# Attention, routed experts and feed-forward: the routing's logits spread over the attention's second half, routing and experts in one program part, and unread matmuls in the routing's waits

### What is the reference?

```python
def _attn_ref(q, k, v, tau):                 # q, k, v: (4, 8, 576, 64)
    scores = (1.0 / np.sqrt(q.shape[-1])) * np.matmul(q, k.transpose(0, 1, 3, 2))
    thresh = np.max(scores, axis=-1, keepdims=True) - tau
    scores = np.where(scores >= thresh, scores, -1000000000.0)
    attn = np.exp(scores - np.max(scores, axis=-1, keepdims=True))
    attn = attn / (np.sum(attn, axis=-1, keepdims=True) + 1e-09)
    return np.matmul(attn, v)

def _moe_ref(x, expert_emb, tau, w1, w2):    # x: (2304, 512), 8 experts, w1: (8, 512, 1024)
    xn = x / (np.linalg.norm(x, axis=-1, keepdims=True) + 1e-06)
    en = expert_emb / (np.linalg.norm(expert_emb, axis=-1, keepdims=True) + 1e-06)
    logits = xn @ en.T / tau
    expert_idx = np.argmax(logits, axis=1)
    probs = np.exp(logits - logits.max(-1, keepdims=True))
    probs /= probs.sum(-1, keepdims=True) + 1e-09
    gate_w = probs[np.arange(N), expert_idx]
    for e in range(E):
        mask = expert_idx == e
        out[mask] = gate_w[mask, None] * (np.maximum(x[mask] @ w1[e], 0.0) @ w2[e])
    return out

def _moe2_ref(x, w_gate, w_val, w_out):      # w_gate, w_val: (512, 1536)
    g = x @ w_gate
    return (g * (1.0 / (1.0 + np.exp(-g))) * (x @ w_val)) @ w_out

def reference(**kwargs):
    x = attn_out.transpose(0, 2, 1, 3).reshape(B * S, H * D)     # 2304 tokens x 512
    return _moe2_ref(x=_moe_ref(x=x, **moe_kwargs), **moe2_kwargs)
```

### Which lines change?

- The logits are made in 20 units of up to four 128x128 blocks. The first batch half (9 token tiles) takes one unit for each tile; the second half takes units over two tiles and two chunks of features, then units over one chunk, as its heads come ready. 17 of them are placed behind steps 1, 4 and 7 of pairs 10 to 15; three follow the last step. The partial logits of the second half are added by VectorE.
- The last pair's values are scaled as they leave PSUM, and the rows of the second half are stored in two parts.
- The routing becomes a part of the experts' block, with its buffers in a spare region. The loads of the second expert's weights are all issued there.
- TensorE gets 6, 20 and 14 matmuls whose result nobody reads: ahead of the ranks, ahead of the inverse and ahead of the first expert's transposes.

```diff
+LAST = STEPS - TILES
+
+
+def logit_units():
+
+
+
+    units = [(((t, t + 1), range(KC)), (10 + t // 3, 1 + 3 * (t % 3))) for t in range(TILES)]
+    units += [(((TILES + 2 * n, min(TILES + 2 * n + 2, 2 * TILES)), range(0, 2)), (13 + n // 3, 1 + 3 * (n % 3)))
+              for n in range(5)]
+    thirds = ((0, 4), (4, 8), (8, 9))
+    units += [(((TILES + a, TILES + b), range(2, 3)), (15, 1 + 3 * n)) for n, (a, b) in enumerate(thirds)]
+    units += [(((TILES + a, TILES + b), range(3, 4)), None) for a, b in ((0, 4), (5, 9), (4, 5))]
+    return units
+
+
+LOGIT_UNITS = logit_units()
+HEADS_4_5 = TILES + 7
 
 
 def unit_order():
 
-    order, token_tiles = [], list(range(2 * TILES))
+    behind = {at: n for n, (_, at) in enumerate(LOGIT_UNITS) if at}
+    order = []
     for g in range(STEPS):
         order.append((STEP, g))
-        if g >= STEPS - 3:
-            order.append((LOGITS, token_tiles.pop(0)))
-    return order + [(LOGITS, t) for t in token_tiles]
+        if (g // TILES, g % TILES) in behind:
+            order.append((LOGITS, behind[g // TILES, g % TILES]))
+    return order + [(LOGITS, n) for n, (_, at) in enumerate(LOGIT_UNITS) if not at]
 
 
 UNITS = unit_order()
...
-            sp.wait_ge(s_x_last, 1)
-            sp.dma_start(x_rows.rearrange("(t p) f -> p t f", p=128)[:, TILES:2 * TILES, :],
-                         x_sb[:, TILES:2 * TILES, :]).then_inc(s_xrows, 16)
+            sp.wait_ge(s_o_sb, behind(STEPS - 1))
+            sp.dma_start(x_rows.rearrange("(t p) f -> p t f", p=128)[:, TILES:2 * TILES, early:FEAT],
+                         x_sb[:, TILES:2 * TILES, early:FEAT]).then_inc(s_xrows, 16)
...
-            def tokens_t(u, t):
+            def tokens_t(u, n):
+                (first, end), chunks = LOGIT_UNITS[n][0]
                 pe.wait_ge(s_pt_sb, u - 2)
-                pe.wait_ge(s_x, HEADS if t < TILES else PAIRS - 1)
-                if t >= TILES:
-                    pe.wait_ge(s_x_last, 1)
+                pe.wait_ge(s_x, HEADS if first < TILES else HEADS + 2 * chunks[-1] + 1 + (chunks[-1] < KC - 1))
+                if first >= TILES and chunks[-1] == KC - 1:
+                    pe.wait_ge(s_o_sb, behind(LAST + (8 if first == TILES + 4 else end - TILES - 1 - (first > TILES))))
                 dst = scores[u % 3][:].rearrange("p a c -> p (a c)")
-                for c in range(KC):
-                    last = nc.tensor.transpose(dst[:, 128 * c:128 * (c + 1)], x_sb[:, t, 128 * c:128 * (c + 1)], ident[:])
+                for b, (t, c) in enumerate((t, c) for t in range(first, end) for c in chunks):
+                    last = nc.tensor.transpose(dst[:, 128 * b:128 * (b + 1)], x_sb[:, t, 128 * c:128 * (c + 1)], ident[:])
                 last.then_inc(s_pt, 1)
 
...
-            def logits(u):
+            def logits(u, n):
+                (first, end), chunks = LOGIT_UNITS[n][0]
                 pe.wait_ge(s_pt_sb, u + 1)
                 pe.wait_ge(s_o_sb, u - 1)
-                for c in range(KC):
-                    last = nc.tensor.matmul(o_ps[u % 2][:, 0:EXPERTS], prob_t[:, u % 3, 128 * c:128 * (c + 1)],
-                                            emb_t[:, c, :], start=(c == 0), stop=(c == KC - 1))
+                b = 0
+                for t in range(first, end):
+                    dst = o_ps[u % 2][:, EXPERTS * (t - first):EXPERTS * (t - first + 1)]
+                    for c in chunks:
+                        last = nc.tensor.matmul(dst, prob_t[:, u % 3, 128 * b:128 * (b + 1)], emb_t[:, c, :],
+                                                start=(c == chunks[0]), stop=(c == chunks[-1]))
+                        b += 1
...
-            def logits_out(u, t):
+            def logits_out(u, n):
+                (first, end), chunks = LOGIT_UNITS[n][0]
                 act.wait_ge(s_o, u + 1)
-                nc.scalar.activation(logit[:, t, :], o_ps[u % 2][:, 0:EXPERTS], ACT.Copy).then_inc(s_o_sb, 1)
+                if first < TILES:
+                    dst = logit[:, first:end, :]
+                else:
+                    dst = part[:, max(0, chunks[-1] - 1), first - TILES:end - TILES, :]
+                nc.scalar.activation(dst.rearrange("p t e -> p (t e)"), o_ps[u % 2][:, 0:EXPERTS * (end - first)],
+                                     ACT.Copy).then_inc(s_o_sb, 1)
+
+            def last_values_out(u, g):
+                t = g - LAST
+                tile, cols, inv = TILES + row_tile(t), slice(FEAT - D, FEAT), row_inv[:, 1, t:t + 1]
+                act.wait_ge(s_last_inv, 2 * t + 2)
+                if t < 8:
+                    last = nc.scalar.activation(x_sb[:, tile, cols], o_ps[u % 2][:, 0:D], ACT.Copy, scale=inv)
+                else:
+                    for side in range(2):
+                        rows = slice(TAIL * side, TAIL * (side + 1))
+                        last = nc.scalar.activation(x_sb[rows, tile, cols],
+                                                    o_ps[u % 2][rows, V_COLS * side:V_COLS * side + D], ACT.Copy,
+                                                    scale=inv[rows, :])
+                last.then_inc(s_o_sb, 1)
...
+            def last_sum_inv(g):
+                t, u = g - LAST, UNIT_OF[STEP, g]
+                dve.wait_ge(s_o, behind(g))
+                if t == 0:
+                    dve.wait_ge(s_x, PAIRS - 2)
+                if t < 8:
+                    last = V.tensor_scalar(row_sum[:, 1, t:t + 1], o_ps[u % 2][:, D:D + 1], 1e-9, None, ALU.add)
+                else:
+                    for side in range(2):
+                        rows = slice(TAIL * side, TAIL * (side + 1))
+                        last = V.tensor_scalar(row_sum[rows, 1, t:t + 1],
+                                               o_ps[u % 2][rows, V_COLS * side + D:V_COLS * side + D + 1],
+                                               1e-9, None, ALU.add)
+                last.then_inc(s_last_inv, 1)
+                dve.wait_ge(s_last_inv, 2 * t + 1)
+                V.reciprocal(row_inv[:, 1, t:t + 1], row_sum[:, 1, t:t + 1]).then_inc(s_last_inv, 1)
...
+                if g - 2 >= LAST:
+                    last_sum_inv(g - 2)
+            last_sum_inv(STEPS - 2)
+            last_sum_inv(STEPS - 1)
+            dve.wait_ge(s_o_sb, UNIT_OF[LOGITS, HEADS_4_5] + 1)
+            V.tensor_tensor(part[:, 0, :, :], part[:, 0, :, :], part[:, 1, :, :], ALU.add).then_inc(s_part, 1)
+            dve.wait_ge(s_part, 1)
+            dve.wait_ge(s_o_sb, len(UNITS))
+            V.tensor_tensor(logit[:, TILES:2 * TILES, :], part[:, 0, :, :], part[:, 2, :, :], ALU.add)
...
-def routing(nc, weights, slot_rows, x_rows, w1, w2, logit, squares, norm, best, consts, s_xrows, pos, token_of, slot_tab):
-
-
-
-
-    with ExitStack() as ctx:
+class Routing:
+
+
+    def __init__(self, nc, ctx, weights):
+        T, E = TOK_TILES, EXPERTS
+        at = [weights.spare]
...
+WARM = (6, 20, 14)
...
-            for c in range(2, CHUNKS):
+            for c in range(CHUNKS):
                 load_chunk(sp, weights, stage[c], expert_chunk(w1, w2, 1, c), c)
...
-            for i in range(2, ROWS_AHEAD):
+            nc.gpsimd.memset(r.onehot_b[:, T, :], 0.0).then_inc(s_pad, 1)
+            pool.wait_ge(s_xrows, 48)
+            pool.wait_ge(s_tok, 1)
+            for i in range(ROWS_AHEAD):
                 slot_rows.load(nc, i)
             for i in range(SURE_SLOTS):
                 turn(i)
...
+            def keep_warm(n):
+                w = weights.ring[0][:, 0, 0, :]
+                for _ in range(n):
+                    nc.tensor.matmul(yp[:], w[:, 0:128], w[:, 0:PSUM_BANK], start=True, stop=True)
+
+            keep_warm(WARM[0])
+            pe.wait_ge(s_pad, 1)
+            pe.wait_ge(s_oh, 1)
+            nc.tensor.matmul(r.rank_ps[:], consts.below_b[:], r.onehot_b[:], start=True, stop=False)
+            for d in range(1, T + 1):
+                last = nc.tensor.matmul(r.rank_ps[:, d:T + 1, :], consts.ones_b[:], r.onehot_b[:, 0:T + 1 - d, :],
+                                        start=False, stop=(d == T))
+            last.then_inc(s_rank, 1)
+            keep_warm(WARM[1])
+            pe.wait_ge(s_row, 1)
+            for t in range(T):
+                last = nc.tensor.matmul(r.inv[:], r.row_b[:, t, :], r.token_b[:, t, :, :], start=(t == 0), stop=(t == T - 1))
+            last.then_inc(s_inv, 1)
+            keep_warm(WARM[2])
             rows_t(0, 0, 16)
+            pe.wait_ge(s_tab, 1)
             hidden(0)
             rows_t(1, 1, 16)
...
+            for t in range(TILES, T):
+                if t > TILES:
+                    act.wait_ge(s_sq, t - TILES)
+                nc.scalar.activation(r.sq[:], x_sb[:, t, :], ACT.Square, accum_out=squares[:, t:t + 1]).then_inc(s_sq, 1)
+            act.wait_ge(s_sq, TILES)
+            nc.scalar.activation(norm[:], squares[:], ACT.Sqrt).then_inc(s_norm, 1)
             rows_hi(0)
             relu(0)
             rows_hi(1)
+            act.wait_ge(s_tab, 1)
```

(202 more changed lines are left out.)

15 lines of the change are left out of this document (3 added, 12 removed).

### Where does the old version spend its time?

One profiled execution on the slowest core, in us unless ns is written; L12 is line 12 of the kernel. 1 busy time (PEld: TensorE's weight loads), 2 busy tenths in 40 slices (PEclk: granted clock), 3 DMA queues, 4 the chain that ended last, 5 costly groups with the idle time before them and its releaser, 6 DMA issues. The chain is left out here.

```text
span 1208.6 us, 19211 instructions
## 1 busy us (share of the span) xinstructions
PE 1138.5 (94%) x6797; PEld 1048.8 (87%) x6798; DVE 542.6 (45%) x892; ACT 506.1 (42%) x896; POOL 244.3 (20%) x185
## 2 busy tenths in 40 slices
PE   5999999999999769999999948999999999999997
PEld 4999999999989757888888837999999999999996
DVE  4677777777750246366334334232322322323221
ACT  4677777888753426255334423122221211212211
POOL 1433445364300011112111120303030030100000
PEclk9999999999985579999999978999999999999999
DMA  4122332452002136356345232101010010000000
GB/s 158 58 92 98 129 100 95 150 180 69 2 1 79 70 126 217 137 197 229 114 172 191 70 109 86 53 1 53 1 37 17 2 53 1 27 1 1 27 1 26
DMA packets 34528, 97.50 MB, mean 81 GB/s; under 512 B 2952, under 2 KB 2952, under 8 KB 34448
## 3 DMA queue, kind: packets, MB, share of 16 engines
q1 hardware_dynamic: 27712, 74.88, 17.9%
q0 software_dynamic: 6560, 21.50, 5.3%
q10 hardware_dynamic: 176, 0.02, 0.0%
HBM read 79.61 MB, written 16.78 MB: 80 GB/s over the span
## 5 line engine op out<-in xcount | busy, mean ns | idle before, releaser
L340 PE MATMUL o_ps<-v_in,prob_t 128*128 128x66 f32 (+1 forms) x1440 | 185.7, 278 | 0.0
L340 PEld LDWEIGHTS o_ps<-v_in,prob_t 128*128 128x128 f32 x1440 | 180.5, 199 | 0.0
L1362 DVE TENSOR_TENSOR act_in<-gp,sig 128x384 f32<-128x384 f32 x72 | 40.1, 557 | 277.9 <-ACT sig L1308 277.9
L391 ACT ACTIVATE prob_t<-scores 128x640 f32<-128x640 f32 (+1 forms) x162 | 112.9, 697 | 102.6 <-PE scores L314 88.5
L1308 ACT ACTIVATE sig<-gp 128x384 f32<-128x384 f32 x72 | 35.4, 491 | 282.1 <-PE vp L1253 282.1
L487 DVE TENSOR_REDUCE neg_max<-scores 128x1 f32<-128x576 f32 x144 | 109.0, 757 | 96.8 <-PE scores L304 96.6
L499 DVE SCALAR_TENSOR_TENSOR prob<-scores,thresh,expo 128x576 f32<-128x576 f32 x144 | 116.4, 808 | 2.8 <-ACT expo L384 2.8
L314 PE MATMUL scores<-ident,prob 128*128 128x128 f32 x720 | 106.6, 280 | 4.7 <-DVE prob L499 4.7
L304 PE MATMUL scores<-kt_hi,qt 128*128 128x288 f32 x320 | 105.2, 345 | 5.0 <-DVE kt_lo L549 3.0
L384 ACT ACTIVATE expo<-scores,neg_max 128x576 f32<-128x576 f32 x144 | 107.5, 747 | 3.8 <-DVE neg_max L487 3.8
L1253 PE MATMUL gp<-f_xt_hi,w_hi 128*128 128x384 f32 x288 | 99.9, 347 | 1.5 <-DVE f_xt_lo L1351 1.4
(11 more groups left out here) (192 smaller groups left out, 2158.0 us busy)
## 6 DMA issues: line engine op xcount, KB each, us to landing
stage<-in_moe_w SPq DMA_DIRECT2D x18, 1024.0 KB, 5.7
stage_more<-in_moe_w SPq DMA_DIRECT2D x14, 1024.0 KB, 7.6
q_raw<-in_q SPq DMA_DIRECT2D x16, 640.0 KB, 5.3
k_raw<-in_k SPq DMA_DIRECT2D x16, 576.0 KB, 4.0
ys<-y_out POOLq DMA_DIRECT2D x21, 256.0 KB, 2.4
v_in<-in_v SPq DMA_DIRECT2D x16, 330.0 KB, 3.1
x_rows<-x_sb SPq DMA_DIRECT2D x2, 2304.0 KB, 8.4
stage<-in_moe_w_val SPq DMA_DIRECT2D x3, 1024.0 KB, 5.7
```

The lines of the kernel that those rows point to most:

```text
L340: last = nc.tensor.matmul(dst, prob_t[:, u % 3, 128 * c:128 * (c + 1)], src, start=(c == 0), stop=(c == KEY_CHUNKS - 1))
L391: nc.scalar.activation(prob_t[:, u % 3, 0:cols], scores[u % 3][:].rearrange("p a c -> p (a c)")[:, 0:cols], ACT.Copy).then_inc(s_pt_sb, 1)
L1362: nc.vector.tensor_tensor(act_in[:], gp[f % 2][:, 0:GT], sig[:], ALU.mult).then_inc(s_c, 1)
```

### How long did it take before?

| | |
|---|---|
| time, median of 3 runs | 1203.71 us (1200.86 to 1206.81) |
| the profiled execution | time 1210.39 us, span 1208.6 us |
| mean granted TensorE clock | 0.952 of full speed |
| TensorE matmul busy | 1138.5 us (94%) |
| VectorE, ScalarE, GpSimd busy | 542.6 us (45%), 506.1 us (42%), 244.3 us (20%) |

### What was expected?

The prediction took TensorE to bound the attention until its last steps. Waits 27, low clock 94, VectorE's additions 1, less 5 given back, sum to 117 us more, so 1320 us, range 1200 to 1345.

### What happened to the run time?

New time over old: 1.0301, so slower.

| | before | after |
|---|---|---|
| time, median of 10 runs each | 1204.89 us (1200.86 to 1210.78) | 1240.06 us (1236.68 to 1249.99) |
| ratio, after to before | | 1.0301, 95% interval 1.0267 to 1.0334 |
| the profiled execution | time 1210.39 us, span 1208.6 us | time 1248.78 us, span 1246.8 us |
| matmul busy | 1138.5 us | 1153.6 us |
| mean granted clock | 0.952 | 0.952 |

The change made the kernel 35 us slower.

The account below looks back on a forecast made before the run.

Parts of the forecast that it names:

- The waits: Logits units between attention steps: two TensorE waits of 1.82 us exist, 15 more are added, 27 us.
- The clock: Attention from pair 10 on: the first added wait drops the clock lastingly; some 52 steps go from 2.3 to 4.1 us, 94 us.
- the logits' price: Logits moved from the tail into the attention: same price at the low clock, 1.09 + 1.71 us for four blocks, change 0.
- the rival forecast: Attention: clock stays 2.4 GHz through short waits, logits cost 22 us less, about 1204 us; faster 0.12, same 0.12.
- VectorE's additions: Logits of the second batch half: VectorE's two additions of partial logits cost 1 us.
- One program part and the unread matmuls: Routing and experts' start: gathers started sooner and a warm TensorE at the experts' first transposes give back about 5 us.

### Why was the prediction wrong in size and right in direction?

The prediction was 1320 us with a range of 1200 to 1345, slower by 116 us; measured were 1240.06 us, slower by 35 us, a ratio of 1.0301 (1.0267 to 1.0334).

**The main cause: VectorE's order makes TensorE wait at each logits unit that stands between two steps.** The change spreads 17 small units of TensorE work, which make the routing's logits, between the attention's steps. VectorE takes the maximum of step g+1 before it masks step g. With a unit in between, TensorE issues the scores of step g+1 only just ahead of the transposes of step g, so a maximum (0.76 us) and a mask (0.81 us), with the threshold between them, stand open: 1.82 us. The changed kernel has 17 such places. From the scores of step 92 (of 144) to the routing, the stretch meant in all that follows, TensorE's idle time went from 4.8 to 39.8 us. With one edit to the changed kernel, the mask ahead of the maximum at those 17 places, the kernel took 1197.17 us, 0.9992 of the time before (0.9941 to 1.0043): the whole loss was gone. With that order left as it was and 14 of the 17 units moved behind the last step instead, it took 1206.79 us, 1.0029 (0.9999 to 1.0059).

**The waits: right, a little short.** The prediction counted 15 more waits of 1.82 us, 27 us. Measured were 17 of about 1.82 us, 12 of about 0.48 us and one of 0.22 us, 37.1 us together, against 3.9 us before; TensorE's idle time in the stretch grew by 35.0 us in all. The short kind was not foreseen: it stands at the step whose turn has neither scores nor a product with the values to hide the mask, only the small logits products.

**The clock: this is the step that failed.** The prediction let the first wait drop the clock for good, so that 52 steps took 4.1 instead of 2.3 us each: 94 us. The first wait did drop it, but not for good. In the profiled execution the clock fell at about 231.6, 241.8, 279.4, 313.5, 337.4, 412.5 and 426.2 us, so at 7 of the 17 long waits, inside the wait or within 2 us behind it; 3 of the others came while it was low already. It rose again, mostly in 3 to 7 us; only the falls at 337.4 and 426.2 us lasted long, 38 and 24 us. In sum it was low for 82 us of this stretch against 61 us before, and TensorE's busy time in it grew by 10.8 us. That is the measured size of the term of 94 us, with the logits' price, which had been set to 0, in it; and this execution had a lower clock than most, so it is rather an upper end. What the clock cost at all, and not only against before, is a second question: with 7 unread matmuls in each long wait the low clock shrank to 20 us and the kernel took 1228.17 us instead of 1240.06, 1.0197 (1.015 to 1.0243) of the time before. So the clock cost about 12 us that filling could give back, and the rest of the loss was the waits themselves.

The error lay in what a single case can carry. The kernel before shows a low pace from 13 to 36 us at the start, and a low clock from 352.9 to 438 us. The prediction read the first as the time that this mix of work needs to bring the clock back. It read that from the pace, 21 matmuls in 4 us; the clock column of that window says 1.00, but the changed kernel with the mask ahead of the maximum has the same 21 matmuls in those 4 us at a granted clock of 0.50. The level was thus read rightly, and its duration was not: the changed kernel, with the same work there, was at full pace by 20 us (37 matmuls in the 4 us from 20 to 24, against 21 before). And the second belongs to a tail of small products and long idle times, not to full steps. The duration of the low pace at the start varied between executions by more than 10 us; the forecast should have had a range, from 3 us up.

The Trainium skill, "TensorE: Matmul & The Clock Gate", section "A second HAM failure mode: psum-queue depth-cycling", describes another kernel in which TensorE idles so often for moments between groups of matmuls that the clock oscillates between its two levels. The trace agrees: idle times of 0.48 to 1.83 us every few us, and a clock that fell seven times at them and rose again. Taken as the forecast it would have given a clock that goes down and up instead of one that stays down.

**The logits' price: wrong in how it came about.** The prediction set the move of the logits to zero, since they would again run at the low clock. They mostly did not: 13 of the 17 spread units had their products at 2.4 GHz, where eight products took 0.96 us instead of the 1.71 us of the kernel before. But the 22 us that this was to gain by the rival forecast did not show in the sum, as attention steps ran at 1.2 GHz in their place: TensorE's busy time in the stretch rose from 175.8 to 186.6 us. With the mask ahead of the maximum it was 169.2 us, so there a part of the gain did come, and 14.6 us of idle time, against 4.8 us before, used it up.

**VectorE's additions: small, as forecast.** They were given 1 us and took 0.21 and 0.23 us.

**One program part and the unread matmuls: too high.** The change also makes routing and experts one program part and gives TensorE unread matmuls in the routing's waits. The prediction let this give back 5 us, by an earlier gather of tokens and a TensorE at full clock for the experts' first work. From the routing's first instruction to the first expert's first product the trace shows a gain of 1.4 us. The way from the finished token list to the experts' first transposes became shorter by 1.8 us (6.3 us to 4.5 us); the six unread matmuls ahead of the ranks stand in their way and cost 1.0 us (VectorE waited 2.58 us for the ranks instead of 1.63 us). The clock was up when the inverse was made, but it fell again in the waits ahead of the experts' first products, which began at 1.2 GHz as before. The lines after, of the six unread matmuls ahead of the ranks, of the transposes (1.86 us of waiting, now for the gather itself, instead of 6.83) and of the first products:

```profile
454.66 2.90 PE L960 MATMUL yp<-w_hi 128*128 128x512 f32 x6 [0.86 <-PEq L174]
471.69 0.66 PE L910 MATMUL xb<-ident,x_in 128*128 128x128 f32 x4 [1.86 <-DMA x_in<-x_rows,token_of]
474.03 1.22 PE L925 MATMUL hp<-w_hi,xt_hi 128*128 x2 [1.68 <-DVE xt_lo L1081]
475.04 1.05 PE L925 MATMUL hp<-w_lo,xt_hi 128*128 x2
...
477.50 0.63 PE L925 MATMUL hp<-w_lo,xt_hi 128*128 x2
```

Two products took 1.05 us at first and 0.63 us only from 477.5 us on, 3.5 us into them; before, they took 1.05 us at first too.

**What stays open.** Whether idle times below 1 us drop the clock is not shown. In the kernel with the mask ahead of the maximum, unread matmuls in its waits of 0.48 us and about 0.9 us took the low clock from 40 to 18 us in the two profiled executions, but over ten executions of each kernel the mean granted clock was nearly the same (0.966 to 0.984 without, 0.974 to 0.981 with), and so was the time (1203.51 us, 1.0017 of before, 0.9989 to 1.0045). Why the clock fell at 7 long waits and at 7 others did not is open too.

### What carries over to other kernels?

Before work is put between the steps of a software pipeline, write down for each engine what it does in order and how far ahead its inputs are issued: a unit that takes a turn of the look-ahead uncovers whatever the other engines do in program order in between. When the trace of before already has one such unit, its wait times the number of places that are added is a good first term (1.82 x 15 = 27 us of the 35 us of added idle time). What a granted clock does after a short wait should be priced as a range over all the low stretches that a trace has, and from more executions than the profiled one: here the mean clock of the same kernel went from 0.952 to 0.971. Last, try to take a wait away by order before filling it: here reordering gave 3.1%, filling 1.0%.

### What did the runs show of the hardware that was not expected?

- Waits of TensorE of 1.82 us dropped the granted clock, but not each of them: 7 of the 14 that began at the high clock did.
- In the attention's full mix the clock came back from 1.2 to 2.4 GHz in 3 to 7 us after five falls, but took 37 and 24 us after two; at the kernel's start, on the same work, it was up by 20 us in one execution and at 36 us in the other.
- Small products alone don't drop it: with the long waits filled, 17 logits units in the attention left 20 us of low clock out of 203 us.
